# Bucket-masked attention and two MLPs: the mask from twelve rows of bits, the scores held in SBUF, head 0 placed by engines

### Which function is being tuned?

```python
q_bits = (np.einsum('bhsd,dk->bhsk', q, proj) > 0).astype(np.int64)
k_bits = (np.einsum('bhsd,dk->bhsk', k, proj) > 0).astype(np.int64)
q_bucket = np.sum(q_bits * powers, axis=-1)
k_bucket = np.sum(k_bits * powers, axis=-1)
mask = q_bucket[:, :, :, None] == k_bucket[:, :, None, :]
scores = scale * np.matmul(q, k.transpose(0, 1, 3, 2))
scores = np.where(mask, scores, -1000000000.0)
scores = scores - np.max(scores, axis=-1, keepdims=True)
attn = np.exp(scores)
attn = attn / (np.sum(attn, axis=-1, keepdims=True) + 1e-09)
attn_out = np.matmul(attn, v)
# x = attn_out as (1536, 512)
h = x @ moe_w_in                       # 512 -> 2048, Mish
x = (h * np.tanh(softplus(h))) @ moe_w_out
h = x @ moe2_w_in                      # 512 -> 1024, SoLU and layer norm
solu = h * softmax(h)
out = (layer_norm(solu) * g_ln) @ moe2_w_out
```

### What was edited?

- The mask. Each bit gives two rows of marks, one from the bit and one from its complement, twelve rows per half of the tokens. The bits themselves are turned into marks by one VectorE operation per head (a factor and an addend per partition), placed by four smaller DMAs. The two code matmuls of every head, and the second mark operation, are gone. The rest of the marks' rows are zeroed once.
- The scale and the sign go into q: GpSimd multiplies qk_raw by a factor per partition before the split of each head, so the scores come negated and scaled.
- VectorE's row maximum (now a minimum) writes the 128x768 scores, held down to FLOOR, into SBUF in 32 bits (`held`) where it wrote 16-bit values nobody read. ScalarE's exponential reads `held`. Scores of tile n wait for the row maximum of tile n-2 and no longer for its exponential, and the row maximum of tile n waits for the exponential of tile n-2.
- Head 0. Its low parts are placed by GpSimd and ScalarE, not by DMA; its bits are made in two halves; the marks are written straight into q_lm and k_hm by four VectorE operations. ScalarE's first operation waits for the table of factors as well.

```diff
-            bits = sb(att, "bits", [P, HALF], F32R)
-            junk = sb(att, "junk", [P, 2, 2, HALF], BF16)
+            marks = sb(att, "marks", [P, HALF], F32R)
+            bits = sb(att, "bits", [P, HALF], F32)
+            held = sb(att, "held", [P, 2, SEQ], F32)
...
+                    for half in range(2):
+                        cols = slice(HALF * half, HALF * half + HALF)
+                        for to, row in ((q_lm, MARKS * half), (k_hm, 32 + MARKS * half)):
+                            sp.dma_start(to[DH:DH + MARKS, s, cols].bitcast(F32),
+                                         marks[row:row + MARKS].bitcast(F32)).then_inc(s_md, 16)
...
-                place(0, 0)
...
+                    nc.gpsimd.tensor_scalar(qk_raw[:, s], qk_raw[:, s], factor[0], None, ALU.mult).then_inc(s_scaled, 1)
+                    pool.wait_ge(s_scaled, i)
                     nc.gpsimd.tensor_copy(qk_hi[:, s], qk_raw[:, s]).then_inc(s_hi, 1)
...
+                nc.gpsimd.tensor_copy(q_lm[0:DH, 0], qk_lo[0:DH, 0]).then_inc(s_first, 1)
...
                     nc.scalar.activation(probs[:, jj % 2].rearrange("p (a n) -> p a n", a=2),
-                                         ps[jj % 2][:, :, 0:HALF], ACT.Exp, bias=nmax[:, jj % 2:jj % 2 + 1],
-                                         scale=SCALE, accum_out=rowsum[:, jj // QT, jj % QT, 0:1]).then_inc(s_exp, 1)
+                                         held[:, jj % 2].rearrange("p (a n) -> p a n", a=2), ACT.Exp,
+                                         bias=nmax[:, jj % 2:jj % 2 + 1], scale=-1.0,
+                                         accum_out=rowsum[:, jj // QT, jj % QT, 0:1]).then_inc(s_exp, 1)
...
                 act.wait_ge(c_proj, 16)
+                act.wait_ge(c_first, 16)
...
+                act.wait_ge(s_bits0, 1)
+                nc.scalar.activation(minus_lo[:], bit_bank(0, 0)[DH:DH + BITROWS], ACT.Copy,
+                                     scale=-1.0).then_inc(s_neg0, 1)
+                act.wait_ge(s_bits, 1)
+                nc.scalar.activation(minus_lo_2, bit_bank(0, 1)[DH:DH + BITROWS], ACT.Copy,
+                                     scale=-1.0).then_inc(s_neg, 1)
                 nc.scalar.activation(k_hl[0:DH, 0], qk_hi[DH:P, 0], ACT.Copy).then_inc(s_first_a, 1)
...
+                nc.scalar.activation(k_hl[DH:P, 0], qk_lo[DH:P, 0], ACT.Copy).then_inc(s_first_a, 1)
...
-                def mark(i, half):
+                def mark(i):
...
-                    nc.vector.tensor_scalar(marks[:, HALF * half:HALF * half + HALF], pm[:, 0:HALF],
-                                            -EPS, None, ALU.max).then_inc(s_mk, 1)
+                    nc.vector.tensor_scalar(marks[0:BITROWS], bits[0:BITROWS], factor[2][0:BITROWS],
+                                            factor[3][0:BITROWS], ALU.mult, ALU.add).then_inc(s_mk, 1)
...
                     dve.wait_ge(s_sc, n + 1)
-                    upto(s_max, dve, n - 1)
-                    nc.vector.tensor_scalar(junk[:, j % 2], ps[j % 2][:, :, 0:HALF], -SCALE, None, ALU.mult,
-                                            ALU.min, accum_out=nmax[:, j % 2:j % 2 + 1]).then_inc(s_max, 1)
+                    upto(s_exp, dve, n - 1)
+                    nc.vector.tensor_scalar(held[:, j % 2].rearrange("p (a n) -> p a n", a=2), ps[j % 2][:, :, 0:HALF],
+                                            FLOOR, None, ALU.min, ALU.min,
+                                            accum_out=nmax[:, j % 2:j % 2 + 1]).then_inc(s_max, 1)
...
+                for half, (from_, done) in enumerate(((bits, s_bit0), (bits_2, s_bit))):
+                    cols = slice(HALF * half, HALF * half + HALF)
+                    dve.wait_ge(done, 1)
+                    for to, row in ((q_lm, 0), (k_hm, 32)):
+                        rows = slice(row, row + MARKS)
+                        nc.vector.tensor_scalar(to[DH:DH + MARKS, 0, cols], from_[rows], factor[2][rows],
+                                                factor[3][rows], ALU.mult, ALU.add).then_inc(s_mk0, 1)
...
-                def code_sums(i, half):
-                    nc.tensor.matmul(code_bank(i, half), codes_sb[:, half, :], bits[:],
-                                     start=True, stop=True).then_inc(s_code, 1)
...
-                    upto(s_exp, pe, n - 1)
+                    upto(s_max, pe, n - 1)
```

More of the change, by code:

```diff
@@ L43 @@
 SCALE = float(DH) ** -0.5
-A, EPS = float(2 ** 120), float(2.0 ** -40)
-BITROWS = 32
+BIG, FLOOR = float(2.0 ** 80), float(2.0 ** 79)
+MARKS = 2 * NBITS
+BITROWS = 32 + 2 * MARKS
 FIRST_PAD = 96
@@ L112, in build @@
         s_lo0 = sem("first_qk_lo_half")
+        s_scaled = sem("pool_qk_scaled")
         s_hi = sem("qk_hi_ready")
@@ L123, in build @@
         s_bit = sem("dve_bits")
-        s_code = sem("pe_code_sums")
         s_mk = sem("dve_marks")
-        s_qm = sem("act_first_q_marks")
+        s_bits0 = sem("pe_first_bit_sums_half")
+        s_neg0 = sem("act_first_minus_lower_sums_half")
+        s_bit0 = sem("dve_first_bits_half")
+        s_mk0 = sem("dve_first_marks")
         s_md = sem("marks_placed")
@@ L190, in build @@
             LOAD = 16
+            factor = [factors_sb[:, k:k + 1] for k in range(4)]
             PLACED_HI, PLACED_LO, MARKED = 4 * 16, 2 * 16, 4 * 16
@@ L383, in h2, with bit_bank @@
                 last.then_inc(s_h2, 1)
-            def code_bank(i, half):
+            def bit_bank(i, half):
                 if isinstance(i, int) and i == 0 and half == 1:
@@ L450, in place @@
                     upto(s_sc, sp, QT * (i - 1))
-                    if i > 0:
-                        place_hi(i, s)
+                    place_hi(i, s)
                     sp.wait_ge(s_lo, i + 1)
@@ L462, in place_hi, with place_marks @@
                         sp.dma_start(to.bitcast(F32), qk_hi[DH:P, s].bitcast(F32)).then_inc(s_dh[s], 16)
-                def place_marks(i, s, half):
+                def place_marks(i, s):
                     if not exists(i, NHEAD):
                         return
-                    sp.wait_ge(s_mk, 2 * i + half + 1)
+                    sp.wait_ge(s_mk, i)
                     upto(s_sc, sp, QT * (i - 1))
[L469 to L472, removed]
+                    for half in range(2):
[3 more added lines that the diff above has]
+                                         marks[row:row + MARKS].bitcast(F32)).then_inc(s_md, 16)
                 def spread_inverse(i, h):
@@ L517, in body @@
                         if i == 0:
[L518 to L519 removed]
+                            place_marks(i + 1, 1 - h)
                         spread_inverse(before, 1 - h)
@@ L531, in body @@
                         load_qk(i + 4, h)
-                        place_marks(i + 2, h, 0)
+                        place_marks(i + 2, h)
                 for t in range(NPAIR):
@@ L572, in split_qk @@
                         upto(s_dh[s], pool, PLACED_HI * (head - 1 + s))
-                        pool.wait_ge(s_dl[s], PLACED_LO * head)
+                        upto(s_dl[s], pool, PLACED_LO * (head - 1 + s))
+                    nc.gpsimd.tensor_scalar(qk_raw[:, s], qk_raw[:, s], factor[0], None, ALU.mult).then_inc(s_scaled, 1)
+                    pool.wait_ge(s_scaled, i)
                     nc.gpsimd.tensor_copy(qk_hi[:, s], qk_raw[:, s]).then_inc(s_hi, 1)
@@ L629, in _ @@
                 pool.wait_ge(s_first, 2)
-                pool.wait_ge(s_first_a, 2)
                 pool.wait_ge(s_lo, 1)
+                nc.gpsimd.tensor_copy(q_lm[0:DH, 0], qk_lo[0:DH, 0]).then_inc(s_first, 1)
+                pool.wait_ge(s_first, 3)
+                pool.wait_ge(c_first, 16)
                 split_qk(1, 1, 0)
+                pool.wait_ge(s_first_a, 3)
                 split_v(0, 0, 0)
@@ L699, in _ @@
                 act.wait_ge(c_proj, 16)
+                act.wait_ge(c_first, 16)
                 act.wait_ge(c_zero, 4)
-                nc.scalar.activation(p_both[:, :, 0:BITROWS], proj_raw[:], ACT.Copy).then_inc(c_phi, 1)
-                nc.scalar.activation(p_up[:, :, 0:BITROWS], proj_raw[:], ACT.Copy).then_inc(c_phi, 1)
+                for to in (p_both, p_up):
+                    nc.scalar.activation(to[:, :, 0:BITROWS], proj_raw[:], ACT.Copy, scale=factor[1]).then_inc(c_phi, 1)
                 for half, ready in enumerate((s_hi0, s_hi)):
@@ L711, in _ @@
                 nc.scalar.activation(q_hh[0:DH, 0], qk_hi[0:DH, 0], ACT.Copy).then_inc(s_first_a, 1)
-                nc.scalar.activation(k_hl[0:DH, 0], qk_hi[DH:P, 0], ACT.Copy).then_inc(s_first_a, 1)
[L713 to L717, removed]
+                act.wait_ge(s_bits0, 1)
[4 more added lines that the diff above has]
+                                     scale=-1.0).then_inc(s_neg, 1)
+                nc.scalar.activation(k_hl[0:DH, 0], qk_hi[DH:P, 0], ACT.Copy).then_inc(s_first_a, 1)
+                act.wait_ge(s_lo0, 1)
+                act.wait_ge(s_lo, 1)
+                nc.scalar.activation(k_hl[DH:P, 0], qk_lo[DH:P, 0], ACT.Copy).then_inc(s_first_a, 1)
```

(114 more changed lines are left out.)

21 lines of the change are left out of this document (7 added, 14 removed).

### Where does the old version spend its time?

The page is one execution under the profiler, slowest core; times in us unless marked ns, Lnnn a source line. Parts: engine busy times, 40 slices in busy tenths (PEclk is TensorE's granted clock), DMA queues, the critical chain, the costliest instruction groups (busy, mean ns, idle before and its releaser), DMA issues. The chain is left out here.

```text
span 631.0 us, 10527 instructions
## 1 busy us (share of the span) xinstructions
PE 622.6 (99%) x3396; PEld 539.8 (86%) x3396; DVE 453.8 (72%) x855; ACT 397.5 (63%) x733; POOL 190.9 (30%) x171
## 2 busy tenths in 40 slices
PE   8999999999999999999999999999999999999997
PEld 5899999999999988888888888888888878888886
DVE  4898989999889967976566555576666657475652
ACT  5898898888889966764454444565555345454452
POOL 6248668676867620000000000000000023232330
PEclk9999999999999999999999999999999999999999
DMA  7686999878687422330000000011110022323231
GB/s 216 184 211 174 225 238 215 207 201 209 176 228 180 96 60 64 110 103 18 0 1 0 1 1 2 18 50 51 51 49 19 1 67 68 84 68 84 66 83 51
DMA packets 51957, 61.97 MB, mean 98 GB/s; under 512 B 30032, under 2 KB 36432, under 8 KB 51920
## 3 DMA queue, kind: packets, MB, share of 16 engines
q1 hardware_dynamic: 28400, 55.58, 33.6%
q10 hardware_dynamic: 23520, 5.93, 4.1%
HBM read 25.40 MB, written 3.19 MB: 45 GB/s over the span
## 5 line engine op out<-in xcount | busy, mean ns | idle before, releaser
L780 DVE TENSOR_SCALAR_CACHE_REDUCE junk<-scores 128x768 bf16<-128x768 f32 x96 | 91.4, 953 | 18.5 <-PE scores L889 18.3
L786 DVE TENSOR_TENSOR pt_lo<-probs_t,pt_hi 128x512 fp32r<-128x512 f32 x144 | 95.9, 685 | 6.1 <-ACT pt_hi L687 4.5
L1031 ACT ACTIVATE u_sb<-h 128x512 f32<-128x512 f32 x48 | 28.7, 598 | 112.4 <-PE h L362 112.4
L1184 POOL TENSOR_TENSOR st<-st 128x1 f32<-128x1 f32 x12 | 10.7, 893 | 289.5 <-DVE st L1284 289.5
L671 ACT ACTIVATE probs<-scores,nmax 128x768 f32<-128x768 f32 x96 | 86.4, 900 | 8.0 <-DVE junk L780 7.2
L687 ACT ACTIVATE pt_hi<-probs_t 128x512 fp32r<-128x512 f32 x144 | 81.9, 598 | 13.8 <-PE probs_t L903 10.3
L903 PE MATMUL probs_t<-id_sb,probs 128*128 128x128 f32 x576 | 81.0, 274 | 0.7 <-DVE pt_lo L786 0.7
L927 PE MATMUL pv_out<-pt_hi,v_hl 128*128 128x256 f32 x288 | 79.0, 304 | 0.0
L903 PEld LDWEIGHTS probs_t<-id_sb,probs 128*128 128x128 f32 x576 | 67.8, 140 | 7.7 <-issue 1.2
L927 PE MATMUL pv_out<-pt_lo,v_hl 128*128 128x256 f32 x288 | 72.5, 281 | 0.0
L1109 DVE TENSOR_SCALAR u_sb<-u_sb 128x512 f32<-128x512 f32 x48 | 20.5, 427 | 66.1 <-ACT u_sb L1031 65.9
(11 more groups left out here) (134 smaller groups left out, 1502.2 us busy)
## 6 DMA issues: line engine op xcount, KB each, us to landing
w_raw<-in_w SPq DMA_DIRECT2D x16, 512.0 KB, 4.2
qk_raw<-in_qk_t SPq DMA_DIRECT2D x15, 384.0 KB, 5.7
q_hh<-qk_hi SPq DMA_DIRECT2D x30, 192.0 KB, 4.6
w_raw<-in_w SPq DMA_DIRECT2D x16, 256.0 KB, 2.6
v_raw<-in_v SPq DMA_DIRECT2D x16, 192.0 KB, 3.9
q_lm<-qk_lo SPq DMA_DIRECT2D x16, 192.0 KB, 4.9
k_hl<-qk_lo SPq DMA_DIRECT2D x16, 192.0 KB, 5.4
moved<-pv_sb SPq DMA_DIRECT2D x16, 192.0 KB, 3.7
```

The source lines that it names most:

```text
L780: nc.vector.tensor_scalar(junk[:, j % 2], ps[j % 2][:, :, 0:HALF], -SCALE, None, ALU.mult, ALU.min, accum_out=nmax[:, j % 2:j % 2 + 1]).th ...
L786: nc.vector.tensor_tensor(blocks(pt_lo, jj, g), bankful(jj, g), blocks(pt_hi, jj, g), ALU.subtract).then_inc(s_pl[b], 1)
```

### How long did it take before?

| what | value |
|---|---|
| time, median of 3 | 632.85 us (632.81 to 633.2) |
| the profiled execution: its time, its span | 632.77 us, 631.0 us |
| busy over the span: PE, PEld, DVE, ACT, POOL | 622.6, 539.8, 453.8, 397.5, 190.9 us |
| granted TensorE clock | full in all 40 slices |
| 30 to 250 us, busy: PE, PEld, DVE, ACT, POOL | 219.46, 209.02, 195.99, 188.83, 138.16 us |
| 30 to 250 us, waits of POOL for the products with v, for the moved halves | 35.4, 28.2 us |

### Faster or slower?

New time over old: 1.0059, so slower.

The changed kernel takes 636.49 us (636.1 to 637.29) against 632.83 us: 1.0059 times as long, with a 95% interval of 1.0046 to 1.0071. It is 3.7 us slower where 6.3 us less was forecast. The profiled execution took 636.18 us, with a span of 634.4 us.

The account below looks back on a forecast made before the run. TensorE was taken to set the pace in the attention part. Dropped code matmuls 5.1 us, slack 0.5 us and earlier third scores 0.7 us sum to 6.3 us less, so 626.6 us, range 624.2 to 630.0 us.

Parts of the forecast that it names:

- 5.6 us less was forecast: Loop over the heads: 5.1 us from the dropped code matmuls and about 0.5 us from TensorE's slack.
- the first scores start at nearly 9.7 us as before, the third ones 0.7 us earlier: Start of the kernel: added work also ends at nearly 9.7 us; third scores, freed from the exponential, gain about 0.7 us.
- TensorE sets the pace, so 30 x 0.17 = 5.1 us come off the loop: Attention loop: 30 code matmuls, 0.17 us each, leave the queue of TensorE, idle only 0.4 us; 5.1 us saved.
- the dropped mark is 8 us less for VectorE: Attention loop: VectorE drops one of two 532 ns mark operations per head, about 8 us; the remaining one reads SBUF.
- GpSimd's scaling pass costs 0.9 us and is hidden: Each head: 128x768 scaling pass, about 0.9 us going by the 828 ns cast, hidden in GpSimd's 64 us of waiting.
- 32-bit scores lengthen each maximum by 0.3 us, and the time is about 637 us: Loop: each of 96 maxima 0.3 us longer, VectorE 1.8 us more per head, about 637 us; chance of slower 0.05.
- The 0.5 us forecast for the slack of the held scores: Attention loop: scores wait for the maximum, not the exponential, giving TensorE slack worth about 0.5 us over the loop.

### Why was the prediction wrong?

**The main cause.** The change makes the way to the first scores 2.6 us longer and the end of head 0 3.3 us later (32.15 against 28.83 us), and the loop over the other 15 heads, which was to give back more than that, gives 1.1 us (204.9 against 205.9 us). On both ways VectorE's mark operations stand in front of TensorE. Two runs show it in the end time. With the marks of head 0 protected from GpSimd and the start built without the factors the kernel took 634.53 us instead of 636.49; with the loop's mark cut to 8 columns it took 632.85 us. The two weren't tried together. Of the 9.9 us between the forecast of 626.6 us and the measured time, by the profiled executions, the start makes up 4.0 us (0.7 us earlier was forecast, 3.3 us later came), the loop 4.5 us (5.6 us less was forecast, 1.1 us came) and the untouched MLP 1.1 us.

**Forecast: the first scores start at nearly 9.7 us as before, the third ones 0.7 us earlier.** This is the step that failed first: they started at 12.34 and 16.03 us, 2.63 and 3.21 us later than before. Three parts of it were priced at almost nothing or left out.
- ScalarE's first operation now waits for the second constant load, and it and the next multiply by a factor: it started at 4.15 instead of 3.53 us and head 0's high part at 4.72 instead of 3.84 us. With the wait and the factors left out the first scores started 0.9 us earlier (10.11 us, against 11.03 with the marks alone protected).
- The four small marks took 3.2 us in a row, from 9.00 to 12.19 us, all on VectorE. Before, ScalarE and VectorE wrote two each side by side, from 8.44 to 9.48 us. The bits of the first half were ready at 7.86 us, but VectorE's order puts both bit operations ahead of the first mark. Their 12 rows don't make them short: 384 columns took 0.47 us each when GpSimd was quiet. With GpSimd at work three of the four took 0.86 to 0.91 us, which cost another 1.2 us.
- The third scores no longer wait for the exponential, but TensorE executes in order, and here it came late itself. Before the first scores it was idle for 3.00 us, and then in this execution its granted clock was 0.83 on average between 10 and 20 us (the mean of 1.2 and 2.4 GHz stretches), while with the 8-column mark it was 1.00 after the same idle time and the third scores started at 14.59 us. So a late start can cost another 1.4 us, in some executions and not in others. With the 8-column mark, the five executions with a granted clock of 0.999 or more on average took 631.58 to 632.35 us, and the six with 0.996 to 0.997 took 632.85 to 634.54 us. Of the changed kernel's four, three had 0.997 (636.18 to 637.29 us) and one 1.0 (636.1 us), so the fall of the clock is a small part of its loss. The kernel before had 0.999 or 1.0 in each of 19 executions.

**Forecast: TensorE sets the pace, so 30 x 0.17 = 5.1 us come off the loop.** The price was right (the code matmuls took 0.18 us each from the queue, 27 recorded ones in the loop 4.8 us). The matmuls are gone, but most of their time came back as waiting before the transposes. The average head went from 13.73 to 13.66 us, where 13.39 was expected. A busy share near 100% hid that VectorE, busy for 196 of 220 us, is the other half of the loop: with two buffers of scores and a fixed order of tiles, the two wait for each other in turn. TensorE now arrives early where VectorE still has work. Its weight loads' idle time before the transposes went from 6.7 to 9.7 us between 30 and 250 us, with 4.2 us put down to VectorE instead of 1.2. Adding up in each trace the distance from each transpose to the next matmul, over the loop, shows that the kernels without the code matmuls differ there and hardly anywhere else:

| kernel | loop | of it at the transposes | the rest |
|---|---|---|---|
| before | 205.9 us | 55.2 us | 150.7 us |
| changed | 204.9 us | 58.6 us | 146.3 us |
| its mark read from PSUM (no collisions) | 204.1 us | 57.8 us | 146.3 us |
| its mark cut to 8 columns, from PSUM | 202.8 us | 56.6 us | 146.2 us |
| without GpSimd's scaling pass (long marks) | 210.3 us | 64.0 us | 146.3 us |

So the dropped matmuls gave about 4.5 us in every one of them, and in the changed kernel the transposes took 3.4 us of it back. Collisions of the mark with GpSimd are 0.8 us of these 3.4, the columns of the mark 1.2 us, and 1.4 us stay even with 8 columns.

**Forecast: the dropped mark is 8 us less for VectorE.** VectorE lost two PSUM marks of 532 ns per head and got one that reads SBUF, which takes 0.43 us undisturbed but 629 ns on average, because it is held up by GpSimd: up to 1.65 us in the changed kernel beside a product with two inputs, and, with the scaling pass left out, 2.00 us where it started 0.06 us behind a GpSimd subtraction of 1.84 us. The Trainium skill, "SBUF — State Buffer", section "SBUF: two separate sides", has GpSimd and VectorE (in its two-port modes) share a pair of ports, taken as an exclusive lock "for the whole instruction" by whichever starts first. The trace agrees for GpSimd's two-input operations, with this 2.00 us. For the scaling pass of 2.21 us the measurement decides: a mark that began 0.07 us behind its start took 1.04 us, but one that began 0.82 us behind took 0.43 us, wholly inside the pass, so the lock isn't held throughout. Read from PSUM the mark never collided (627 to 660 ns in 15 heads) and the loop was 0.8 us shorter.

**Forecast: GpSimd's scaling pass costs 0.9 us and is hidden.** It took 2.28 us, where the cast whose price it was given takes 0.83 us. It wasn't wholly hidden, as it stretched marks to 0.83 and 1.04 us, the second with a head of 14.06 us behind it. What it costs in the end time isn't shown: the kernel without it was slower still, 642.87 us, because GpSimd's other operations then met a mark in nearly every second head.

**Named as the strongest way to slower: 32-bit scores lengthen each maximum by 0.3 us, and the time is about 637 us.** The 637 us was near the truth by luck. The maximum took 952 ns, as before, and with the held scores undone the kernel took 637.05 us, no less than with them. Nor does the sum give 637 us: VectorE's busy time of about 12.2 us per head (an estimate, 196/220 of a head of 13.73 us) with 1.8 us more and some 0.5 less is 13.5 us, still under 13.73. The 0.5 us forecast for the slack of the held scores is neither shown nor refuted; the exponential from SBUF took 934 ns instead of 900 from PSUM.

**What stays open.** The two repaired parts are worth 2.0 and 3.6 us; if they added up, an estimate from these two runs, the kernel would take 630.9 us, 4.3 us above the forecast. Some of that is the 0.7 us at the start that never came, some the 1.4 us that stay at the transposes even with the 8-column mark, and 1.1 us were lost in the untouched MLP; no experiment takes these apart. With head 0's marks protected, 1.3 us came back as a wait of TensorE for GpSimd's later work on head 1.

### What carries over to other kernels?

Work taken off an engine that looks 99% busy only shortens a loop by its full price if no other engine stands at the same tile. Look at the second busiest engine's order before counting the gain, and at what remains beside the dropped instructions.
Price a new short operation on the start's critical path by its columns and by what GpSimd does meanwhile, since the first use of an operand waits for all of them: four marks were priced at almost nothing here and cost 3.2 us.
A VectorE operation from SBUF to SBUF can be faster alone (0.43 us against 0.63 from PSUM) and still the worse choice beside GpSimd: from PSUM the loop was 0.8 us shorter here.

### What did the runs show of the hardware?

- The same VectorE mark of 56x384 took 429 ns at best and 2.00 to 2.17 us at worst, depending on which GpSimd operation it met and when. GpSimd's two-input operations held it to their end; beside the scaling pass it counted where in the pass the mark began (0.07 us behind its start: 1.04 us; 0.28: 0.83 us; 0.72 to 0.83: 0.43 us). Less work on GpSimd (the scaling pass left out) made the kernel 6.4 us slower by moving the phase.
- After the same idle time of 3.0 us TensorE's granted clock fell to 1.2 GHz for some 3 us in one execution and stayed at 2.4 GHz in another.
- In the MLP one tile of 10.37 us took 11.43 us. There the two issues of the transposing DMA took 3.67 us together; the group in the changed kernel (durations in ns: least, median, most):

```profile
L1223 ACTq DMA_TRANSPOSE turned_planes<-planes x22: 1247/1272/2302, 507.7 to 613.9; - x22
```

The longest issue before was 1336 ns. The same tile was long in all seven traces of the changed kernel and its variants (10.72 to 11.54 us) and not in that of before. In all seven a 16 KB transfer of an instruction queue (q8) begins 0.1 to 0.7 us after the long issue has begun, and the issue ends 0.5 us after that transfer (in the changed kernel: issue 559.65 to 561.95 us, transfer 560.19 to 561.41 us). Before, that transfer (556.34 to 557.28 us) was over when the issue began at 557.42 us. This fits an engine that waits for its instructions, and a loss that hangs on where the tile falls in time; no run tests it.
